# Products of the identity ahead of the first attention scores, and one transfer moved forward

## What was changed

In front of the first scores TensorE now makes 22 products of the identity with itself (fp32, 128x128 with 128 columns) into the bank OP[:, 1], whose content is written again before it is read: 9 once the identity is there, 8 after the first high part of Q, 5 after the first low part of K. In steps 2, 3 and 4 of the first pair it makes 8 more between scores and transposes (4, 2 and 2). On SyncE the copy QO of the second pair is issued as soon as its source is there, ahead of the third pair's Q and K, and the loads of the first two units of weights and of the gains go behind the second pair's V.

```diff
--- before.py
+++ after.py
@@ -309,9 +309,6 @@
             sp.dma_start(cum_dram[:, 0], cum_hi.bitcast(F32)).then_inc(cum_out, 16)
             sp.dma_start(cum_dram[:, 1], cum_lo.bitcast(F32)).then_inc(cum_out, 16)
             load_v(0, 0, 0)
-            for u in range(2):
-                load_unit(u)
-            sp.dma_start(gcol[:], g_col).then_inc(gcol_in, 16)
             sp.wait_ge(cum_out, 32)
 
             for k in range(B * PAIRS):
@@ -319,6 +316,9 @@
                 if k + 1 < B * PAIRS:
                     wait(sp, scores_done, 2 * QB * k)
                     load_decay(*at)
+                if k == 0:
+                    sp.wait_ge(q_hi, 4)
+                    load_qo(*at)
                 if k + 2 < B * PAIRS:
                     if k == 0:
                         sp.wait_ge(qo_first, 2)
@@ -328,12 +328,16 @@
                         sp.wait_ge(k_lo, 2 * k)
                         sp.wait_ge(q_lo, 2 * k)
                     load_qk(*after, k % 2)
-                if k + 1 < B * PAIRS:
+                if 1 <= k < B * PAIRS - 1:
                     sp.wait_ge(q_hi, 2 * (k + 2))
                     load_qo(*at)
                 if k + 1 < B * PAIRS:
                     wait(sp, pv_done, QB * k)
                     load_v(*at, (k + 1) % 2)
+                if k == 0:
+                    for u in range(2):
+                        load_unit(u)
+                    sp.dma_start(gcol[:], g_col).then_inc(gcol_in, 16)
 
 
             for mlp, sc in PHASES:
@@ -1011,6 +1015,17 @@
 
         @block.tensor
         def _(pe):
+            def warm(count):
+
+                for _ in range(count):
+                    pe.matmul(OP[:, 1, 0:P], ident[:], ident[:], start=True, stop=True)
+
+            pe.wait_ge(consts, 1)
+            warm(9)
+            pe.wait_ge(q_hi, 1)
+            warm(8)
+            pe.wait_ge(klo_first, 1)
+            warm(5)
             pe.wait_ge(consts, 2)
             pe.wait_ge(padded, 4)
 
@@ -1078,9 +1093,13 @@
             def batch(b, first=False, last=False):
                 for n in range(STEPS):
                     scores(b, n, 0)
+                    if first and T_LAG <= n < QB:
+                        warm(3 if n == T_LAG else 1)
                     if n >= T_LAG or not first:
                         transposes(b, n - T_LAG, 0)
                     scores(b, n, 1)
+                    if first and T_LAG <= n < QB:
+                        warm(1)
                     if n >= T_LAG or not first:
                         transposes(b, n - T_LAG, 1)
                     for c, _ in root_events((MS_AT + 1,), b, n):
```

## The computation

```python
def _attn_ref(q, k, v, s):                    # q, k, v (4, 8, 576, 64); s (4, 8, 576)
    scale = 1.0 / np.sqrt(D)
    scores = scale * np.matmul(q, k.transpose(0, 1, 3, 2))
    cum = np.cumsum(np.maximum(s, 0.0), axis=-1)
    bias = -(cum[:, :, :, None] - cum[:, :, None, :])
    scores = np.where(causal, -1000000000.0, scores + np.minimum(bias, 0.0))
    scores = scores - np.max(scores, axis=-1, keepdims=True)
    attn = np.exp(scores)
    attn = attn / (np.sum(attn, axis=-1, keepdims=True) + 1e-09)
    return np.matmul(attn, v)

def _moe_ref(x, w_gate, w_val, w_out, rms_g):  # x (2304, 512), 512 -> 1536 -> 512
    rms = np.sqrt(np.mean(x * x, axis=-1, keepdims=True) + 1e-06)
    xn = x / rms * rms_g
    g = xn @ w_gate
    return (g * (1.0 / (1.0 + np.exp(-g))) * (xn @ w_val)) @ w_out

def _moe2_ref(x, w_in, w_out):                 # 512 -> 2048 -> 512
    h = x @ w_in
    return (h - np.tanh(h)) @ w_out

# reference: attention, heads side by side as (2304, 512), then _moe_ref, then _moe2_ref
```

## The kernel as it stood

| | |
|---|---|
| median of 3 runs | 1016.12 us (1015.96 to 1018.23) |
| time of the profiled execution | 1018.68 us |
| its span in the profile | 1016.9 us |
| mean granted clock of TensorE | 0.999 |
| busy: TensorE | 992.6 us, 98% |
| busy: vector engine | 757.7 us, 75% |
| busy: scalar engine | 543.4 us, 53% |
| busy: GpSimd | 575.5 us, 57% |

### One profiled run, no edit

One profiled execution on the slowest core, in us unless ns is written; L12 is line 12 of the kernel. 1 busy time (PEld: TensorE's weight loads), 2 busy tenths in 40 slices (PEclk: granted clock), 3 DMA queues, 4 the chain that ended last, 5 costly groups with the idle time before them and its releaser, 6 DMA issues.

```text
span 1016.9 us, 18062 instructions
## 1 busy us (share of the span) xinstructions
PE 992.6 (98%) x6084; PEld 911.7 (90%) x6084; DVE 757.7 (75%) x1533; ACT 543.4 (53%) x1161; POOL 575.5 (57%) x560
## 2 busy tenths in 40 slices
PE   5999999999999999999999999999999999999998
PEld 4777777779999999999999999999889988899887
DVE  6788988878788768787676767687757977478543
ACT  5677777765543555544544445554445544455432
POOL 6977988956885039780168840498006960079200
PEclk9999999999999999999999999999999999999999
DMA  8344444312122212122212221222214122131122
GB/s 274 93 141 135 139 140 142 95 34 83 63 67 80 63 63 82 64 73 65 71 63 71 77 73 52 75 72 75 71 42 145 64 82 66 65 125 57 52 63 93
DMA packets 48267, 87.75 MB, mean 86 GB/s; under 512 B 5074, under 2 KB 14290, under 8 KB 48178
## 3 DMA queue, kind: packets, MB, share of 16 engines
q1 hardware_dynamic: 48178, 86.60, 27.2%
HBM read 77.28 MB, written 4.87 MB: 81 GB/s over the span
## 4 chain that ended last, share of the span: by engine, by line
PE 91%; DVE 5%; issue 2%; ACT 2%; DMA 1%; SPq 0%; POOL 0%; DVEq 0%
PE BK L1100 26%; PE BK L1102 26%; PE BK L1101 26%; PE OP L1069 5%; PE TP L1053 5%; PE SC L1038 3%; DVE PR L785 2%; PE SC L1039 1%; ACT PR L540 1%; DVE X L818 1%; DMA Qraw<-in_qT 1%; DVE PT L807 0%; ACT PR L560 0%; PE BK L1156 0%; DVE NM L785 0%
## 5 line engine op out<-in xcount | busy, mean ns | idle before, releaser
L1100 PE MATMUL BK<-XC,WU 128*128 128x384 f32 x840 | 281.8, 335 | 0.1
L1102 PE MATMUL BK<-XC,WU 128*128 128x384 f32 x840 | 280.7, 334 | 0.0
L1101 PE MATMUL BK<-XC,WU 128*128 128x384 f32 x840 | 280.7, 334 | 0.0
L405 POOL TENSOR_TENSOR ST<-ST 128x256 f32<-128x256 f32 x60 | 61.7, 1028 | 298.3 <-DMA ST<-in_w_up 298.0
L884 DVE TENSOR_TENSOR WU<-ST,WU 128x512 fp32r<-128x512 f32 x177 | 178.4, 1013 | 0.0
L1100 PEld LDWEIGHTS BK<-XC,WU 128*128 128x128 f32 x840 | 157.7, 188 | 1.3 <-issue 0.6
L1101 PEld LDWEIGHTS BK<-XC,WU 128*128 128x128 f32 x840 | 157.7, 188 | 0.3
L1102 PEld LDWEIGHTS BK<-XC,WU 128*128 128x128 f32 x840 | 157.7, 188 | 0.0
L681 ACT ACTIVATE WD<-WR 128x512 fp32r<-128x512 f32 x84 | 53.0, 631 | 169.0 <-PE BK L1102 169.0
L932 DVE TENSOR_TENSOR WD<-WR,WD 128x512 fp32r<-128x512 f32 x84 | 63.0, 750 | 104.4 <-ACT WD L681 104.4
L625 ACT ACTIVATE WU<-ST 128x512 fp32r<-128x512 f32 x177 | 116.8, 695 | 1.0 <-POOL ST L408 1.0
(11 more groups left out here) (112 smaller groups left out, 1948.7 us busy)
## 6 DMA issues: line engine op xcount, KB each, us to landing
ST<-in_w_up SPq DMA_DIRECT2D x120, 256.0 KB, 2.8
WR<-in_w_down SPq DMA_DIRECT2D x84, 256.0 KB, 2.6
Kraw<-in_kT SPq DMA_DIRECT2D x15, 576.0 KB, 4.2
Qraw<-in_qT SPq DMA_DIRECT2D x15, 576.0 KB, 6.1
out_rows<-HF SPq DMA_DIRECT2D x18, 256.0 KB, 2.1
QO<-QA SPq DMA_DIRECT2D x15, 288.0 KB, 6.3
Vt<-in_v SPq DMA_DIRECT2D x16, 256.0 KB, 2.9
Kraw<-in_kT SPq DMA_DIRECT2D x2, 288.0 KB, 3.5
```

Source lines behind the costliest of these rows:

```text
L405: pool.tensor_tensor(raw[:, 3], raw[:, 6], raw[:, 5], ALU.add).then_inc(s_done, 1)
L1100: pe.matmul(dst, w(0), x(0), start=start, stop=False, skip_group_check=skip_group_check)
L1101: pe.matmul(dst, w(0), x(1), start=False, stop=False, skip_group_check=skip_group_check)
L1102: return pe.matmul(dst, w(1), x(0), start=False, stop=stop, skip_group_check=skip_group_check)
```

## Timing with the edit

Change in run time: -0.29%.

| | before | after |
|---|---|---|
| median of 7 runs | 1015.96 us (1015.34 to 1018.23) | 1013.68 us (1012.22 to 1014.47) |
| ratio | | 0.9971, 95% interval 0.9962 to 0.9981 |
| time of the profiled execution | 1018.68 us | 1014.47 us |
| its span | 1016.9 us | 1012.7 us |

The change makes the kernel faster by 0.29% by the ratio; the medians are 2.3 us (0.22%) apart. The two traces are 4.2 us apart, because the profiled execution of before was a long one of its kind: 2.7 us above the median of its kernel, where that of after is 0.8 us above its own.

What follows compares the result with a forecast made beforehand. TensorE, running slowly, was taken to set the pace where the change acts. An earlier second pair (3.6 us) and its lost excess (1.7 us) sum to 5.3 us, less 1 us: 1011.8 us expected, range 1008.5 to 1015.0 us.

Steps and rivals of the forecast that it cites:

- Products ahead of the first scores cost nothing once the clock has risen: From 2 to 10.4 us, where TensorE idles: nothing waits for the identity products if the clock has risen by the first scores.
- The second pair starts at 19.5 instead of 23.08 us, and loses its excess of 1.7 us: Second pair of heads: 3.6 us from the earlier start, 1.7 us from lasting 12.87 instead of 14.55 us; sum 5.3 us.
- The microsecond taken off for busy engines and for the eight products: First pair: 1 us off the 5.3 us, for busy vector and scalar engines and scores delayed by products in the gaps.
- The gain reaches the end because TensorE is busy behind it: Behind the second pair: TensorE is 98% busy, so the gain reaches the end unless GpSimd can't keep up.
- a risk by its busy share: Between 40 and 60 us: GpSimd, busy for 9.4 of 10 us, might not keep up, and the gain not reach the end.
- 1016.1 less 4.3 gives 1011.8 us: Whole kernel: the sum of 5.3 us less 1 us, taken off the time before, gives an expected 1011.8 us.
- the outcome that had a chance of 0.18: Whole kernel: the time stays within 0.3% of before, chance 0.18, beside 0.78 for faster and 0.04 for slower.
- the stated range: Whole kernel: a time from 1008.5 to 1015.0 us.
- Slower, if the clock stays low: Before first scores: 22 slow products hold them back 1.5 us, the eight cost 2 us more; about 1018.5 us, slower 0.04.

## Looking back

### Why the prediction came out as it did

**The main cause.** In the first trace of the kernel before, TensorE ran at half its rate up to about 29.2 us, through the first pair of heads and 6 us of the second (transposes of 128 by 128 took 419 ns in the mean from 24 to 29.2 us and 287 ns behind it), and between the two pairs it waited 1.06 us for one transfer, the high part of Q of the second pair, which landed 9.7 us after its issue. The change removes both: TensorE is at full rate from 8.2 us on, the transfer lands after 3.2 us, and the third pair starts at 31.53 instead of 37.63 us. The whole gain needs both parts. With the transfers reordered alone the kernel took 1015.08 us, with the products of the identity alone 1018.05 us, with both 1013.68 us, beside 1016 us before. The products alone bring nothing, because a fast first pair ends at 18.95 us while the scores have to wait for the transfer until 22.75 us: TensorE sat idle for 3.80 us, the granted clock fell from 1.00 to 0.50, and much of the second pair ran at half the rate again, 14.41 us instead of 12.86. With this idle time filled by 17 more products the second pair lasted 12.29 us in the trace, and the third started 1.52 us earlier; the time of 1016.9 us is not clearly different, as both kernels have the ratio 1.0012 to before.

**Products ahead of the first scores cost nothing once the clock has risen (predicted).** Right in the trace of the change: the rate of the products doubled at about 8.2 us, and the first scores started at 10.03 us, 0.37 us earlier than before. It is not so in every execution: in a trace of the kernel without the eight products in the gaps the rate rose only at about 11 us, and the first scores waited until 11.82 us. The Trainium skill, "TensorE: Matmul & The Clock Gate", section "What's actually happening", says that the throttled state is the default and activity releases it; the traces agree, with the rate that doubles at 8.2 us, and show the other direction too, with the fall to 0.50 in an idle time of 3.80 us.

**The second pair starts at 19.5 instead of 23.08 us, and loses its excess of 1.7 us (predicted, 5.3 us in all).** Right in mechanism, a little low in size. The transfer landed at 15.7 us, as the prediction had it (by 17 us). The second pair started at 18.67 us for the first head and at 19.88 us for the second, which waited for GpSimd's last split, at 19.79 us; the prediction had named that as the limit for the whole pair. Pair two lasted 12.86 us. The third pair was 6.10 us ahead of the trace of before. The microsecond taken off for busy engines and for the eight products was not lost there. What the eight cost is open: the first pair lasted 8.64 us with them and 7.54 us in the trace without them, but that one began 1.79 us later, with its data ready for longer.

**The gain reaches the end because TensorE is busy behind it (predicted).** Only in part; this is the weakest step. Of the 6.10 us, 1.14 were lost in the fourth and fifth pair. An addition on the vector engine fell together with a longer operation of GpSimd, 1.67 us instead of 1.09 in the fourth pair and 1.35 instead of 0.56 in the fifth; the sizes fit, though no run moved the operations apart. The prediction had seen GpSimd as a risk by its busy share, as something that can't keep up; here it seems to have held up the vector engine at another moment. Another 0.7 us went in the MLPs of this one execution: the lead was 4.91 us at 877 us, 4.33 us from 950 us on and 4.2 us at the end. Between 915 and 950 us the scalar engine waited 4.1 us there, in three waits, for weights that GpSimd had to split (ST), and neither before nor in the trace without the eight products does this wait stand in that stretch. That trace kept a lead of 5.16 us, so the loss does not come with every execution; why GpSimd was late is open.

**1016.1 less 4.3 gives 1011.8 us (predicted); it was 1013.68 us.** Here is the term that was mis-sized. The gain was read from a trace whose execution took 1018.68 us, and was taken off a median of 1016.12 us. Median against median the change gains 2.3 us, about half of what was forecast, and 0.29% by the ratio, just inside the 0.3% of the outcome that had a chance of 0.18. That 1013.68 us lies in the stated range is owed to its width. Traced against traced, the change gains 4.2 us, which looks like the predicted 4.3; but it is made of 6.10 us at the third pair less 1.9 us lost later, where the prediction had 5.3 us less 1 us for another reason, so that agreement is luck. The kernel before has good executions as well: in a third trace of it, of 1017.04 us, TensorE had no idle time before the second pair, got fast at about 23 us instead of 29.2, and reached the third pair at 35.54 us instead of 37.63. In a second one, of 1018.99 us, it got fast at about 21 us, waited 2.02 us for the transfer, and the granted clock fell to 0.50 until about 28 us. As all three take nearly the same time behind the start of the 16th pair (809.4 to 809.7 us), an execution at the median should have the third pair at about 34.7 us. This is an estimate, from these times and the totals. The change would then gain some 3.2 us up to the third pair, and 2 us behind the fifth, which fits the measured 2.3. That part of what the change gives is there already in most executions of before is thus likely but not shown: none of 1016 us was traced.

**Slower, if the clock stays low (the strongest other way named).** It didn't happen in the traced execution of the changed kernel, where the rate doubled at 8.2 us; the mean granted clock of its runs (0.999 or 1.000) does not tell of a late first rise. The trace without the eight products, which has the same 22 in front, shows this way nearly as it was described: the first scores waited for the products until 11.82 us (11.9 us in the prediction). That execution took 1013.54 us all the same, as its first pair lasted only 7.54 us. So a late rise cost little there. The greater danger lay elsewhere: not that the clock fails to rise, but that it falls again in a wait. With the products alone 9 of 10 runs have a mean granted clock of 0.996 to 0.998, and the kernel took 1018.05 us.

### What to carry to other kernels

Speeding up an engine ahead of a wait makes the wait longer; with TensorE it can even make what follows slower, as here, where the granted clock fell to 0.50 in a wait of 3.80 us, so move the awaited transfer forward in the same change or keep the engine at work up to it. When a gain is read from one trace, look at how far that execution lies above the median of its kernel: a start-up that depends on when a clock rises varies from run to run (the third pair of the kernel before started at 35.54 to 37.63 us), and the trace of a long execution can show a loss that others have only in part. A shift of the whole schedule by some microseconds moves which operations of the vector engine and GpSimd meet; here an addition took 0.56 us where it met none and 1.09 to 1.67 us where it did.

### What the hardware did that was not expected

- The granted clock reads 1.00 in the view while TensorE runs at half its rate, up to its first rise: in the changed kernel the products ran at about 5 records a microsecond and then at about 10, both under 1.00. Only a later fall is shown (0.50 from 23 to 27 us with the products alone).
- The moment of the first rise varies under the same work. The products start at 2.0 us in all four kernels that have them, and the rate doubled at about 6 us (products with the filled wait), 7.5 us (products alone), 8.2 us (the change) and 11 us (the change without the eight in the gaps; there TensorE had waited 0.64 us for data in between).
- The clock fell in an idle time of 3.80 us with the products alone, and around one of 2.02 us in one execution of the kernel before. Both times the granted clock read 0.50 until about 28 us, though TensorE was at work again from 22.75 and from 23.92 us.
